# Three early tiles of the second batch's logits in place of four, and v's first tiles turned by VectorE

## The edit

Early tiles go from four to three; the fourth joins the raw tiles (raw halves start at 2 * EARLY). v's first two tiles are loaded in blocks of 32 columns, within the stream of q and k tiles (after tiles 6 and 8), and VectorE transposes them, in place of TensorE with ScalarE's copies. The first weight chunk is split into high and low parts in two pieces, A11 and A12 ahead of the rest, and p1 of the first period waits for these alone. ScalarE's queue issues the k loads of tiles 1 to 3. The early slices are placed anew.

```diff
-    EARLY = 4
+    EARLY = 3
+    TURN_AT = (6, 8)
...
+        def load_next_k(engine):
+            for g in range(1, QS):
+                engine.dma_start(qk[g][:, 1, :], tiled(k, 0)[g]).then_inc(qk_loaded[g], 16)
...
+            def load_first_v(t):
+                for a, src in both(v, 0, t):
+                    dst = packed((v_sb, v_first)[t], TILE)[a * SQ32:(a + 1) * SQ32]\
+                        .rearrange("p d (n c) -> p d n c", c=SQ32)
+                    sp.dma_start(dst, src).then_inc((v_loaded, v_first_loaded)[t], 16)
...
             for g in range(2, TILES):
                 load_qk(g)
+                if g in TURN_AT:
+                    load_first_v(TURN_AT.index(g))
             load_early(0)
-            for t in range(2):
-                src = v[0, t * TILE:(t + 1) * TILE, :].rearrange("(j p) c -> p j c", p=P)
...
-            load_early(3)
...
             def p1(Q):
-                if u % PAIRS == 0 and u <= LAYER:
+                if Q == 0:
+                    pe.wait_ge(first_lo, 1)
+                elif u % PAIRS == 0 and u <= LAYER:
...
             def p6(Q):
                 pe.wait_ge(p1_copied, Q + 1)
+                if Q == 0:
+                    pe.wait_ge(w_lo, 1)
...
-            early_logits(0, 2)
-            turn_first(0)
+            early_logits(0, 3)
             q_inverse_row(0)
-            turn_first(1)
-            early_logits(2, 5)
+            early_logits(3, 7)
             transpose_probs(0)
-            early_logits(5, 6)
+            early_logits(7, 8)
             fold(0)
-            early_logits(6, 7)
+            early_logits(8, 10)
             fold(1)
-            early_logits(7, 10)
             for k in range(PERIODS):
...
-                    early_logits(10, 12)
+                    early_logits(10, 11)
                 p6(k)
                 p5(k)
-                if k == 0:
-                    early_logits(12, 13)
...
                 p7(k)
                 if k == 0:
-                    early_logits(13, 15)
+                    early_logits(11, 12)
...
                 p4(k)
-                if k == 0:
-                    early_logits(15, 16)
...
 # ScalarE
+            def split_first():
+                act.wait_ge(fold_taken, 1)
+                copy(wsh[:, 0, 0:2 * P], wst[:, 0:2, :].rearrange("p m x -> p (m x)")).then_inc(first_hi, 1)
...
-                if k < 2:
-                    square_early(k + 2)
+                if k == 0:
+                    square_early(2)
...
             load_first(act, 1)
+            load_next_k(act)
...
-            take_first(0)
-            take_first(1)
             split_x(0, 0)
             exp(0)
             copy_probs(0)
             split_x(0, 1)
             take_fold(0)
+            split_first()
             split_x(0, 2)
             split_w(0)
             square_early(0)
...
 # VectorE
+            def turn_first(t):
+                dve.wait_ge((v_loaded, v_first_loaded)[t], 64)
+                for cb, place in enumerate(((B11, B21), (B12, B22))[t]):
+                    last = nc.vector.transpose(xf[:, place, :], packed((v_sb, v_first)[t], TILE)[:, cb, :])
                 last.then_inc(x_tiles, 1)
...
-                    add_early((0, 3, 4, 6)[k], (3, 4, 6, 7)[k])
+                    add_early((0, 3, 5, 5)[k], (3, 5, 5, 5)[k])
...
             add_halves(0)
+            turn_first(0)
+            turn_first(1)
             copy_norm2(0)
...
             split_x(0, 1)
+            split_first()
             combine_w(0)
             split_w(0)
```

More of the change, by code:

```diff
@@ L159, in attention_and_two_mlps @@
         ps_a, ps_b, ps_c, ps_t = bank[0], bank[1], bank[2], bank[7]
-        ps_e, ps_v = bank[6], bank[2:6]
+        ps_e = bank[6]
         y_ps = {(d, t): bank[3 + 2 * t + d] for d in range(2) for t in range(2)}
@@ L180, in attention_and_two_mlps @@
         e_used, e_sq, e_summed, e_kept = sem("e_used"), sem("e_sq"), sem("e_summed"), sem("e_kept")
-        v_first_loaded, v_turned = sem("v_first_loaded"), sem("v_turned")
+        v_first_loaded = sem("v_first_loaded")
         w_loaded = [sem(f"w_loaded{n}") for n in range(QUADS)]
         o_loaded = [sem(f"o_loaded{n}") for n in range(QUADS)]
+        first_hi, first_lo = sem("first_hi"), sem("first_lo")
         w2_loaded, s_ready, w_hi, w_lo = sem("w2_loaded"), sem("s_ready"), sem("w_hi"), sem("w_lo")
@@ L268, in load_qk @@
                 wait(sp, qk_sq, g - QS + 1)
+                if g == 0:
+                    load_first(sp, 0)
                 for n, x in enumerate((q, k)):
-                    if g == 0:
-                        if n == 0:
-                            load_first(sp, n)
+                    if g == 0 or (g < QS and n == 1):
+                        continue
                     elif g < FULL:
@@ L346, in _ @@
                 load_qk(g)
+                if g in TURN_AT:
+                    load_first_v(TURN_AT.index(g))
             load_early(0)
-            for t in range(2):
-                src = v[0, t * TILE:(t + 1) * TILE, :].rearrange("(j p) c -> p j c", p=P)
-                dst = (v_sb, v_first)[t].rearrange("p d n -> p (d n)").rearrange("p (j c) -> p j c", c=C)
-                sp.dma_start(dst, src).then_inc((v_loaded, v_first_loaded)[t], 16)
             load_w(0)
@@ L522, in raw_logits @@
                 mm.then_inc(raw_used, 1)
[L524 to L531, removed]
             def early_logits(first, last):
@@ L794, in keep_early @@
                 copy(s_acc[:, :, :].rearrange("p a b -> p (a b)"), ps_e[:, :]).then_inc(e_kept, 1)
[L796 to L801, removed]
             def take_fold(j):
@@ L818, in split_w @@
                     act.wait_ge(e_summed, 2 * 3 - 1)
-                copy(wsh[:, c, :], wst[:, 0:M, :].rearrange("p m x -> p (m x)")).then_inc(w_hi, 1)
+                m = 2 if j == 0 else 0
+                copy(wsh[:, c, m * P:M * P], wst[:, m:M, :].rearrange("p m x -> p (m x)")).then_inc(w_hi, 1)
+            def split_first():
+                act.wait_ge(fold_taken, 1)
+                copy(wsh[:, 0, 0:2 * P], wst[:, 0:2, :].rearrange("p m x -> p (m x)")).then_inc(first_hi, 1)
             def split_o(j):
@@ L984, in transpose_x @@
                 n = width(u)
-                dve.wait_ge(v_loaded, 16 + 64 * (2 * (u - 1) + t + 1))
+                dve.wait_ge(v_loaded, 64 + 64 * (2 * (u - 1) + t + 1))
                 wait(dve, y_stored, 16 * (u - 1))
@@ L988, in transpose_x @@
                     last = nc.vector.transpose(xf[:, place, 0:n], packed(v_sb, n)[:, cb, :])
+                last.then_inc(x_tiles, 1)
+            def turn_first(t):
+                dve.wait_ge((v_loaded, v_first_loaded)[t], 64)
+                for cb, place in enumerate(((B11, B21), (B12, B22))[t]):
+                    last = nc.vector.transpose(xf[:, place, :], packed((v_sb, v_first)[t], TILE)[:, cb, :])
                 last.then_inc(x_tiles, 1)
@@ L1032, in split_w, with split_first @@
                 dve.wait_ge(w_hi, j + 1)
-                low(wsl[:, c, :], wst[:, 0:M, :].rearrange("p m x -> p (m x)"), wsh[:, c, :]).then_inc(w_lo, 1)
+                m = 2 if j == 0 else 0
+                low(wsl[:, c, m * P:M * P], wst[:, m:M, :].rearrange("p m x -> p (m x)"),
+                    wsh[:, c, m * P:M * P]).then_inc(w_lo, 1)
+            def split_first():
+                dve.wait_ge(first_hi, 1)
+                low(wsl[:, 0, 0:2 * P], wst[:, 0:2, :].rearrange("p m x -> p (m x)"),
+                    wsh[:, 0, 0:2 * P]).then_inc(first_lo, 1)
             def split_o(j):
```

## The program it belongs to

```python
B, N, C = 2, 6080, 256                       # q, k, v: float32
qn = q / (norm(q, axis=1) + 1e-06)           # kn likewise
s = kn.transpose(0, 2, 1) @ qn / tau         # 256 x 256 logits for a batch
a = exp(s - s.max(-1)); a /= a.sum(-1) + 1e-09
x = (v @ a).reshape(B * N, C)
x = square(maximum(x @ w_in, 0)) @ w_out     # d_ff 2048, first MLP
out = square(maximum(x @ w_in2, 0)) @ w_out2 # second MLP
```

## The kernel as it stood

| | before |
|---|---|
| time, median of 3 runs | 2069.57 us (2069.55 to 2069.6) |
| the profiled execution's own time / its span | 2069.47 us / 2067.7 us |
| TensorE matmul busy | 2060.5 us (100%) |
| VectorE busy | 1604.5 us (78%) |
| ScalarE busy | 1196.7 us (58%) |
| first logits matmul / first product of the MLP starts | 3.92 us / 63.70 us |
| granted TensorE clock | 1.0 of full speed |

### Profiler output for the unedited kernel

The page is one execution under the profiler, slowest core; times in us unless marked ns, Lnnn a source line. Parts: engine busy times, 40 slices in busy tenths (PEclk is TensorE's granted clock), DMA queues, the critical chain, the costliest instruction groups (busy, mean ns, idle before and its releaser), DMA issues.

```text
span 2067.7 us, 26196 instructions
## 1 busy us (share of the span) xinstructions
PE 2060.5 (100%) x9304; PEld 1724.0 (83%) x9304; DVE 1604.5 (78%) x2452; ACT 1196.7 (58%) x2067; POOL 1.7 (0%) x8
## 2 busy tenths in 40 slices
PE   9999999999999999999999999999999999999999
PEld 8888888888888888888888888888888888888887
DVE  6898887877889777777797877777777777777776
ACT  5766666555566555555566655555555555555554
POOL 0000000000000000000000000000000000000000
PEclk9999999999999999999999999999999999999999
DMA  9402032110211101101112011011011010110111
GB/s 335 111 11 72 31 82 57 43 36 6 58 44 21 41 1 42 31 10 36 46 31 81 6 36 41 1 42 40 0 42 39 2 41 13 29 41 1 40 21 20
DMA packets 224275, 86.90 MB, mean 42 GB/s; under 512 B 193520, under 2 KB 213488, under 8 KB 221584
## 3 DMA queue, kind: packets, MB, share of 16 engines
q1 hardware_dynamic: 219744, 84.21, 15.7%
q10 hardware_dynamic: 4400, 1.02, 0.3%
HBM read 60.29 MB, written 24.90 MB: 41 GB/s over the span
## 4 chain that ended last, share of the span: by engine, by line
PE 96%; DVE 2%; ACT 1%; issue 0%; DMA 0%; SPq 0%; DVEq 0%; ACTq 0%
PE bank L424 16%; PE bank L423 16%; PE bank L425 16%; PE bank L413 14%; PE bank L414 14%; PE bank L415 14%; PE bank L625 2%; DVE gl L947 0%; DVE g_sb L974 0%; PE bank L576 0%; PE bank L540 0%; PE bank L520 0%; PE bank L518 0%; PE bank L516 0%; DMA qk<-in_k 0%
## 5 line engine op out<-in xcount | busy, mean ns | idle before, releaser
L423 PE MATMUL bank<-gh,oh 128*128 128x512 f32 (+1 forms) x1534 | 594.3, 387 | 0.0
L424 PE MATMUL bank<-gl,oh 128*128 128x512 f32 (+1 forms) x1534 | 594.1, 387 | 0.0
L425 PE MATMUL bank<-gh,ol 128*128 128x512 f32 (+1 forms) x1534 | 594.1, 387 | 0.0
L413 PE MATMUL bank<-xh,wsh 128*128 128x512 f32 (+1 forms) x1344 | 523.5, 389 | 0.4 <-ACT p_sb L684 0.3
L414 PE MATMUL bank<-xl,wsh 128*128 128x512 f32 (+1 forms) x1344 | 520.8, 387 | 0.0
L415 PE MATMUL bank<-xh,wsl 128*128 128x512 f32 (+1 forms) x1344 | 520.6, 387 | 0.0
L947 DVE TENSOR_TENSOR gl<-g_sb,gh 128x512 fp32r<-128x512 f32 (+1 forms) x767 | 491.4, 679 | 1.1 <-ACT gh L684 1.0
L684 ACT ACTIVATE gh<-g_sb 128x512 fp32r<-128x512 f32 (+1 forms) x767 | 460.7, 620 | 28.6 <-DVE g_sb L974 28.0
L684 ACT ACTIVATE p_sb<-bank 128x512 f32<-128x512 f32 (+1 forms) x384 | 227.5, 592 | 330.2 <-PE bank L415 329.9
L974 DVE SCALAR_TENSOR_TENSOR g_sb<-g_sb 128x512 f32<-128x512 f32 (+1 forms) x576 | 395.2, 686 | 18.9
L423 PEld LDWEIGHTS bank<-gh,oh 128*128 128x128 f32 x1534 | 287.9, 188 | 58.6 <-DVE gl L947 1.1
(11 more groups left out here) (119 smaller groups left out, 949.8 us busy)
## 6 DMA issues: line engine op xcount, KB each, us to landing
y_mid<-xf SPq DMA_DIRECT2D x10, 1024.0 KB, 3.9
xf<-y_mid SPq DMA_DIRECT2D x10, 1024.0 KB, 5.3
out<-xf SPq DMA_DIRECT2D x160, 64.0 KB, 2.0
v_sb<-in_v SPq DMA_DIRECT2D x72, 128.0 KB, 3.1
qk<-in_q SPq DMA_DIRECT2D x12, 512.0 KB, 5.5
qk<-in_k SPq DMA_DIRECT2D x12, 512.0 KB, 6.4
w_raw<-in_moe_w_in SPq DMA_DIRECT2D x32, 128.0 KB, 3.9
o_raw<-in_moe_w_out SPq DMA_DIRECT2D x16, 256.0 KB, 5.3
```

What stands on the lines that cost most here:

```text
L413: nc.tensor.matmul(ps[:, 0:n], wsh[:, c, cols], ah, start=first, stop=False, skip_group_check=not first)
L423: nc.tensor.matmul(ps, oh[:, half, c, cols], hi, start=first, stop=False)
L424: nc.tensor.matmul(ps, oh[:, half, c, cols], lo, start=False, stop=False)
L425: return nc.tensor.matmul(ps, ol[:, half, c, cols], hi, start=False, stop=last)
```

## Expected

The prediction took TensorE to bound the kernel, busy nearly all of the span. Terms of -0.4, about +0.3 and +2.7 us were summed as +2.4 us, giving 2072.0 us, range 2067.3 to 2075.0.

## Measured

Run time stayed within half a per cent, up by 0.48%.

The kernel with the change took 2079.65 us (median of 5 runs, 2078.22 to 2081.24) against 2069.57 us before: a ratio of 1.0048, 95% interval 1.0037 to 1.0059. It is 10.1 us slower, and its runs differ by 3 us where the fastest and slowest of before differ by 1.03. The execution that was profiled is the slowest of the five, 2081.24 us with a span of 2079.4 us, 11.7 us above the span of before.

A forecast was written before the change was run, and what follows sets the result against it.

The forecast's parts named there:

- The work of TensorE goes down by 2.3 us: Whole kernel: transposes of v (1.9 us) and an early tile (3.1) leave TensorE, a raw tile (2.7) comes back; net about -2.3 us.
- The shorter opening gives nearly nothing: First period: TensorE reaches the products sooner, then waits for ScalarE; nearly all 5 us taken returns as idle time, about +0.3 us.
- k's early issue by ScalarE's queue gives 0.4 us: Start of the kernel: issuing k's loads earlier may give 0.4 us more, counted as -0.4 us in the sum.
- The sum of these terms is +2.4 us: Whole kernel: -0.4 at the start, about +0.3 by the second period and +2.7 for the raw tile, given as +2.4 us.
- The turning fits in VectorE's 3.12 us of waiting for the norms: Before VectorE reads the norms: it idles 3.12 us there, so four transposes of v, about 0.68 us each, just fit.
- v's loads may push the last tiles by 1 to 3 us: Stream of q and k: eight v loads hold the issuing queue 11 us, so last tiles may land 1 to 3 us later.
- The strongest way to be slower: Before the norms: v's loads hold up the last tiles, so the turning delays the norms by 2 to 3 us; 2075 us.
- The rival that three early tiles are the main cause: Theory at the experiments' start: ScalarE's queue laid bare and the raw tile paid later cause most of the loss; no chance given.

## Looking back

### Why the prediction was wrong

The prediction was 2072.0 us with a range of 2067.3 to 2075.0; 2079.65 us lies above it. The main cause of the 10.1 us is the load of v's first two tiles, 1 MB in eight loads of 32 partitions, in the middle of the stream of q and k, and the slow clock that the waits behind it bring. With v's loads behind the stream as two plain loads, and all else of the change kept, the kernel took 2073.65 us, and the last squaring of q and k went back from 46.95 to 40.21 us (before: 40.08). With v's part alone put into the kernel before, it took 2074.36 us, 4.9 us more than before.

The loss can be split by three runs. It is 3.5 us with v loaded and turned as before and the rest of the change kept (2072.98 us). It is 3.8 us more with v's part, but TensorE's waits filled with matmuls that nobody needs, so that its clock stays full (2076.78 us). It is 2.9 us more without the filling (2079.65 us); that the three give 10.2 is due to the kernel before, which took 2069.47 us beside the first of these runs and 2069.57 beside the last. Of the 2.9 us, about a quarter by the profiled executions belongs to a fall of the clock behind a wait for ScalarE, which is there with v's loads behind the stream too.

- *The work of TensorE goes down by 2.3 us (transposes and an early tile out, a raw tile in).* The one size that a run isolates was nearly right: the raw tile cost 2.9 us, by the lag behind the kernel before that grew from 0.9 to 3.8 us over its two halves, where 2.7 was estimated.
- *The shorter opening gives nearly nothing, because ScalarE's queue with its two squarings of early tiles stands before the copy that the third product waits for.* Right, and the best step: about 0.3 us later by the second period was forecast; with v loaded and turned as before it was 0.33, with v's loads behind the stream 0.48, although in the latter TensorE reached the first product 2.05 us earlier than before. The time saved became a wait of 3.05 us.
- *k's early issue by ScalarE's queue gives 0.4 us.* It gave nothing: TensorE's long run of logits starts at 9.25 us after and at 9.27 before.
- *The sum of these terms is +2.4 us.* As they stand, -0.4, +0.3 and +2.7 give 2.6; the slip of 0.2 us is not what put the time outside the range.
- *The turning fits in VectorE's 3.12 us of waiting for the norms.* Right where the tiles are in time: with v's loads behind the stream VectorE turned v in 2.5 us and still waited 0.94. In the kernel after, the turning made VectorE read the norms 0.87 us late, but what needs them next waited longer for TensorE's slow slices (58.67 us, with its input made by 56.4).
- *v's loads may push the last tiles by 1 to 3 us.* This is the step that failed, and it carries the miss: in the sum it was worth nothing, and the last squaring came 6.9 us later. It was priced only by the time that a queue is held, as if the DMA engines had room. That price was low, 1.41 us a load read from the first two of four loads; all four of them held the queue 7.05 us in the kernel before, 1.76 each. And the engines had little room: they were 92% busy in 16 to 36 us before. With the held queue taken away, by loading v in 1 KB pieces in place of 128 B ones or by issuing its loads through GpSimd's queue, they were full (1.05 and 1.03), the last squaring was still 6.5 and 5.0 us late, and the kernel still took 2078.49 and 2077.74 us. So the load on the DMA engines, which had no price, is enough for nearly all of the loss. Whether the held queue alone would be, no run shows. Nor is it shown why 1 MB delays the tiles by more than the estimated 3.2 us that its bytes take at the rate of before, and whether plain loads of 128 partitions in the same place would.
- *The strongest way to be slower: 2075 us, by v's loads holding up the last tiles.* The mechanism was named, with its size too small, and a second cost was missing: TensorE's clock. After waits of 2.64 and 1.47 us the granted clock was 0.50 in 54 to 58 us, three early slices took 5.47 us in place of 2.84, and after a wait of 3.05 us it was 0.50 again in 78 to 80 us. The Trainium skill, "TensorE: Matmul & The Clock Gate", section "What's actually happening", describes a clock that is gated to half when the engine has been idle and released by activity; the filled waits agree, with a clock of 1.00 throughout and 2.9 us less.

The rival that three early tiles are the main cause falls: the change without v's part costs 3.5 us, and v's part alone made the kernel 4.9 us slower with all four early tiles kept.

### What to carry to other kernels

Before a load is put into a stream, read the stream's DMA share, not only the idle time of the engine that consumes it: at 92% there was room for little here, and a megabyte of another tensor pushed the tiles behind it by 5 us and more. A filler that is taken from TensorE helps only if the wait that it covered goes too; look for the engine whose queue ends next, here ScalarE's. To price a load's hold on its queue, read the whole group of loads, not the first of it. And a wait of TensorE can cost twice, once as idle time and once more as slow matmuls behind it.

### What was not expected of the hardware

Loads of 32 partitions kept the DMA engines long even in larger pieces: with 1 KB pieces of v in the stream, the DMA share was 1.11 at 222 GB/s in 29 to 32 us, against 1.02 at 406 GB/s with q and k alone, in loads of 128 partitions, in 16 to 19.5 us of the kernel before. Whether the 32 partitions or the shorter pieces make the difference is not separated. A wait of TensorE did not always lower its clock: with v's loads issued by GpSimd's queue a wait of 1.10 us before the norms left it at 1.00, where 1.20 us with the 1 KB pieces and 1.47 us in the kernel after were followed by 0.50. That the fall hangs on more than the last wait may be why five runs of the kernel after spread over 3 us; this was not tried.
